# Preparing the last stage's weights in the loop of the stage before, through device memory

**Profiler page.** One profiled execution on the slowest core, in us unless ns is written; L12 is line 12 of the kernel. 1 busy time (PEld: TensorE's weight loads), 2 busy tenths in 40 slices (PEclk: granted clock), 3 DMA queues, 4 the chain that ended last, 5 costly groups with the idle time before them and its releaser, 6 DMA issues.

```text
span 990.0 us, 14685 instructions
## 1 busy us (share of the span) xinstructions
PE 957.6 (97%) x4204; PEld 781.7 (79%) x4204; DVE 773.8 (78%) x1187; ACT 599.7 (61%) x1077; POOL 637.5 (64%) x491
## 2 busy tenths in 40 slices
PE   8799999999999999999998999999999999999997
PEld 6586888888888888878766788888888888888886
DVE  4778989989989899999677776766767667676675
ACT  4555544543544444445677667767777776776765
POOL 4005877776877868789576756756666675665552
PEclk9899999999999999999999999999999999999999
DMA  9651001010000010200210110020011011001001
GB/s 363 247 135 48 17 12 43 1 52 0 11 42 0 11 52 2 107 6 11 94 44 21 43 43 1 1 83 1 1 42 43 1 43 42 0 0 42 0 0 42
DMA packets 19795, 43.19 MB, mean 44 GB/s; under 512 B 7322, under 2 KB 14114, under 8 KB 18978
## 3 DMA queue, kind: packets, MB, share of 16 engines
q1 hardware_dynamic: 18308, 35.63, 10.3%
q0 software_dynamic: 1440, 7.02, 1.9%
HBM read 30.27 MB, written 12.37 MB: 43 GB/s over the span
## 4 chain that ended last, share of the span: by engine, by line
PE 44%; DVE 5%; issue 4%; ACT 3%; DVEq 0%; ACTq 0%
PE bank L1109 18%; PE bank L1127 7%; PE bank L1129 7%; PE bank L1128 7%; PE bank L1051 2%; DVE rem L849 2%; DVE gv L857 1%; ACT sn L605 1%; PE bank L1084 1%; PE bank L1085 1%; PE bank L1083 1%; ACT rnd L598 1%; DVE w2b L819 1%; DVE yo L867 1%; ACT gh L613 0%
## 5 line engine op out<-in xcount | busy, mean ns | idle before, releaser
L367 POOL TENSOR_TENSOR gl<-gv,gh 128x502 fp32r<-128x502 f32 x189 | 244.7, 1306 | 185.6 <-ACT gh L613 185.6
L351 POOL TENSOR_TENSOR al<-act_,ah 128x502 fp32r<-128x502 f32 x144 | 188.8, 1332 | 7.4 <-ACT ah L527 7.4
L346 POOL TENSOR_TENSOR act_<-gate,val 128x502 f32<-128x502 f32 x72 | 115.2, 1600 | 113.7 <-DVE val L778 113.5
L857 DVE TENSOR_TENSOR gv<-sn,bank 128x502 f32<-128x502 f32 x192 | 129.8, 676 | 54.4 <-ACT sn L605 52.5
L849 DVE SCALAR_TENSOR_TENSOR rem<-rnd,bank 128x502 f32<-128x502 int32 x192 | 125.6, 674 | 56.2 <-ACT rnd L598 55.9
L613 ACT ACTIVATE gh<-gv 128x502 fp32r<-128x502 f32 x192 | 118.5, 617 | 79.7 <-DVE gv L857 77.2
L605 ACT ACTIVATE sn<-rem 128x502 f32<-128x502 f32 x192 | 119.1, 621 | 63.5 <-DVE rem L849 63.5
L527 ACT ACTIVATE ah<-act_ 128x502 fp32r<-128x502 f32 x144 | 89.4, 625 | 109.1 <-PE bank L1085 44.9
L1127 PE MATMUL bank<-gh,wo 128*128 128x502 f32 x384 | 150.9, 393 | 4.3 <-DVE yo L867 1.7
L1129 PE MATMUL bank<-gh,wo 128*128 128x502 f32 x384 | 149.7, 390 | 0.0
L1128 PE MATMUL bank<-gl,wo 128*128 128x502 f32 x384 | 149.5, 389 | 0.0
(11 more groups left out here) (144 smaller groups left out, 1775.1 us busy)
## 6 DMA issues: line engine op xcount, KB each, us to landing
xin<-xq SPq DMA_DIRECT2D x6, 1032.0 KB, 7.9
x_d<-xr SPq DMA_DIRECT2D x6, 1004.0 KB, 3.8
xr<-x_d SPq DMA_DIRECT2D x6, 1004.0 KB, 4.9
out<-yo SPq DMA_DIRECT2D x10, 502.0 KB, 2.8
tev<-tev_d POOLq DMA_DIRECT2D x6, 756.0 KB, 9.2
wraw<-w SPq DMA_DIRECT2D x6, 512.0 KB, 7.1
todd<-todd_d POOLq DMA_DIRECT2D x3, 752.0 KB, 8.4
pre<-w SPq DMA_DIRECT2D x8, 256.0 KB, 2.6
```

The costliest lines, as they stand in the source:

```text
L351: nc.gpsimd.tensor_tensor(al[:, f % 2, s, :], act_[:, s, :], ah[:, f % 2, s, :].bitcast(F32), ALU.subtract).then_inc(a_lo, 1)
L367: nc.gpsimd.tensor_tensor(gl[:, e, :], gv[:, e, :], gh[:, e, :].bitcast(F32), ALU.subtract).then_inc(g_lo, 1)
L857: nc.vector.tensor_tensor(gv[:, e, :], sn[:, e % 2, :], bank_of(q, (C11, C12, C22, CHAIN)[e]), ALU.mult).then_inc(gvs, 1)
```

**Old kernel.**

| what | value |
|---|---|
| time, median of 3 runs | 993.27 us (992.95 to 993.43) |
| the profiled execution, its own time / span in the trace | 991.85 us / 990.0 us |
| TensorE (PE) busy | 957.6 us, 97% |
| VectorE (DVE) busy | 773.8 us, 78% |
| GpSimd (POOL) busy | 637.5 us, 64% |
| ScalarE (ACT) busy | 599.7 us, 61% |
| moved by DMA | 43.19 MB, mean 44 GB/s |

**Reference program.**

```python
def reference(x, moe_w_gate, moe_w_val, moe_w_out, moe2_w_in, moe2_w_out):  # x: (2, 3008, 256) f32
    X = np.fft.fft(np.fft.fft(x, axis=1), axis=2)
    x = X.real.reshape(6016, 256)
    gate = 1 / (1 + np.exp(-(x @ moe_w_gate)))     # 256 x 1536
    x = (gate * (x @ moe_w_val)) @ moe_w_out       # 1536 x 256
    h = x @ moe2_w_in                              # 256 x 2048
    return (h * np.cos(h)) @ moe2_w_out            # 2048 x 256
```

**Patch.** All eight packets of `w2` and all of `wo2` are now prepared in chunks 1 to 4 of the gated stage, two of each per chunk. Packets 0 to 3 of `w2` still go straight to their places; packets 4 to 7 and all of `wo2` go to a temporary tile (`w2t`, `wot`), from there to device memory, and are read back once their places are free. The block sums (`combine_w`) move from VectorE to GpSimd. At the edge between the stages ScalarE waits for `outs1` in two steps instead of one and does one rounding later, and the evacuation `evac_c(p - 1, 1)` on VectorE and one remainder at the very end change places with their neighbours.

```diff
+    w2_d = nc.dram_tensor("w2_d", [QN - EARLY, P, 2 * WOP], F32).ap()
+    wo2_d = nc.dram_tensor("wo2_d", [QN, P, 4 * D], F32).ap()
...
+    raw_o = put("raw_o", R + 3104, [2, 2, D])
+    w2t, wot = put("w2t", R + 29544, [2 * WOP], F32R), put("wot", R + 31336, [2, 2, D], F32R)
...
-        def load_w2(i):
-            if i > EARLY:
-                sp.wait_ge(w2_lo, i - 1)
-            elif i:
-                sp.wait_ge(w2_lo, min(i, EARLY - 1))
+        def load_w2(c, k):
+            if c == 1:
+                sp.wait_ge(o1_lo, NO)
             else:
-                sp.wait_ge(o1_lo, NO)
-            sp.dma_start(pre[:, slot_of(i), 0:4, :].rearrange("p a n -> p (a n)"), w2[i]).then_inc(w2_in[slot_of(i)], 16)
+                sp.wait_ge(w2_lo, 2 * c - 3 + k)
+            sp.dma_start(pre[:, k, 0:4, :].rearrange("p a n -> p (a n)"), w2[c - 1 + EARLY * k]).then_inc(w2_in[k], 16)
+
+        def spill_w2(c):
+            sp.wait_ge(w2_lo, 2 * c)
+            sp.dma_start(w2_d[c - 1], w2t[:, :].bitcast(F32)).then_inc(w2_out, 16)
+            sp.wait_ge(w2_out, 16 * c)
 
         def load_wo2(i):
-            if i >= 2:
-                sp.wait_ge(o2_lo, i - 1)
-            if i == 6:
-                sp.wait_ge(evens_v, G1)
-            sp.dma_start(raw_o(i), wo2_in.rearrange("(t p) n -> p t n", p=P)[:, 2 * i:2 * i + 2, :]).then_inc(o2_in[i % 2], 16)
+            sp.dma_start(raw_o[:, i % 2, :, :], wo2_in.rearrange("(t p) n -> p t n", p=P)[:, 2 * i:2 * i + 2, :]).then_inc(o2_in[i % 2], 16)
+
+        def spill_wo2(i):
+            sp.wait_ge(o2_lo, i + 1)
+            sp.dma_start(wo2_d[i], wot[:, :, :, :].rearrange("p l t n -> p (l t n)").bitcast(F32)).then_inc(o2_out, 16)
+            sp.wait_ge(o2_out, 16 * i + 16)
+
+        def reload_w2(fp):
+            for l in range(2):
+                sp.dma_start(w2b[fp - EARLY][l][:, :].bitcast(F32), w2_d[fp - EARLY, :, l * WOP:(l + 1) * WOP]).then_inc(w2_back[fp - EARLY], 16)
+
+        def reload_wo2(i):
+            sp.dma_start(wo2[i][:, :, :, :].rearrange("p l t n -> p (l t n)").bitcast(F32), wo2_d[i]).then_inc(o2_back[i], 16)
 
         def spill(c):
             sp.wait_ge(y1_ev, 4 * c + 4)
             sp.dma_start(x1_d[:, c * 4 * NC:(c + 1) * 4 * NC], xr[:, :, :].rearrange("p a n -> p (a n)")).then_inc(x_out, 16)
 
-        for c in range(EARLY):
-            load_w2(c)
-            spill(c)
-        load_w2(EARLY)
-        load_w2(EARLY + 1)
+        load_w2(1, 0)
+        load_w2(1, 1)
         load_wo2(0)
-        load_wo2(1)
+        for c in range(1, PCH - 1):
+            spill(c - 1)
+            spill_wo2(2 * c - 2)
+            load_wo2(2 * c - 1)
+            if c < EARLY:
+                load_w2(c + 1, 0)
+            spill_wo2(2 * c - 1)
+            if c < EARLY:
+                load_wo2(2 * c)
+            spill_w2(c)
+            if c < EARLY:
+                load_w2(c + 1, 1)
         sp.wait_ge(bv, (PCH - 1) * T1)
         sp.wait_ge(x_out, 16)
         sp.dma_start(xr0[:, :, :].rearrange("p a n -> p (a n)"), x1_d[:, 0:4 * NC]).then_inc(x_back, 16)
         spill(PCH - 2)
-
+        for i, tiles in ((0, 3), (1, 6), (2, 6)):
+            sp.wait_ge(outs1, (PCH - 1) * T1 + tiles)
+            reload_wo2(i)
+        sp.wait_ge(t_lo, OPS)
+        reload_w2(6)
+        sp.wait_ge(outs1, (PCH - 1) * T1 + 9)
+        reload_wo2(3)
+        sp.wait_ge(bv, G1)
+        reload_w2(7)
+        sp.wait_ge(evens_v, G1)
+        for i in (6, 7):
+            reload_wo2(i)
+        sp.wait_ge(a_lo, 2 * G1)
+        for fp in (4, 5):
+            reload_w2(fp)
+        sp.wait_ge(outs1, G1)
+        for i in (4, 5):
+            reload_wo2(i)
 
         def reload(p):
             sp.wait_ge(t_lo, OPS * p)
             sp.dma_start(xr[:, :, :].rearrange("p a n -> p (a n)"), x1_d[:, bass.ds(p * 4 * NC, 4 * NC)]).then_inc(x_back, 16)
 
-        load_wo2(2)
-        load_wo2(3)
         spill(PCH - 1)
         sp.wait_ge(x_out, 16 * PCH)
         reload(1)
-        load_wo2(4)
-        load_wo2(5)
-        load_w2(6)
-        load_wo2(6)
-        load_w2(7)
-        load_wo2(7)
...
-        def wo2_lo(i):
+        def wo2_lo(i, k):
             pool.wait_ge(o2_hi, i + 1)
-            nc.gpsimd.tensor_tensor(wo2[i][:, 1, :, :], raw_o(i), wo2[i][:, 0, :, :].bitcast(F32), ALU.subtract).then_inc(o2_lo, 1)
+            nc.gpsimd.tensor_tensor(wot[:, 1, :, :], raw_o[:, k, :, :], wot[:, 0, :, :].bitcast(F32), ALU.subtract).then_inc(o2_lo, 1)
+
+        def combine_w(c, k, part):
+            one, n = lambda j: pre[:, k, j, :], 2 * c - 1 + k
+            if part == 0:
+                pool.wait_ge(w2_in[k], 16 * c)
+                nc.gpsimd.tensor_tensor(one(4), one(0), one(3), ALU.add).then_inc(w2_s1, 1)
+                nc.gpsimd.tensor_tensor(one(6), one(1), one(0), ALU.subtract).then_inc(w2_s3, 1)
+            else:
+                pool.wait_ge(w2_s1, n)
+                nc.gpsimd.tensor_tensor(one(5), one(4), one(1), ALU.subtract).then_inc(w2_s2, 1)
+                pool.wait_ge(w2_s2, n)
+                nc.gpsimd.tensor_tensor(one(7), one(2), one(5), ALU.subtract).then_inc(w2_s4, 1)
...
             for f in range(T1):
                 low(c, f, False)
+                if f in (2, 3, 6, 7):
+                    combine_w(c, f // 6, (f == 3) + (f == 7))
+                if f in (4, 9):
+                    wo2_lo(2 * (c - 1) + f // 9, f // 9)
...
-            if last and f in (7, 10):
-                wo2_hi(f // 10)
-            if f == 7 and not first and not last:
-                turned_hi(c - 1, w2a[:, bass.ds((c - 1) * 2 * WOP, WOP)])
-
-        def wo2_hi(i):
-            act.wait_ge(o2_in[i % 2], 16 * (i // 2) + 16)
-            nc.scalar.activation(wo2[i][:, 0, :, :], raw_o(i), ACT.Copy).then_inc(o2_hi, 1)
-
-        def turned_hi(i, dst):
-            act.wait_ge(w2_s2, i + 1)
-            act.wait_ge(w2_s4, i + 1)
-            nc.scalar.activation(dst, pre[:, slot_of(i), 1:8, :].rearrange("p a n -> p (a n)"), ACT.Copy).then_inc(w2_hi, 1)
+            if not first and not last:
+                if f in (2, 7):
+                    wo2_hi(c, f // 7)
+                if f == 5:
+                    block_hi(c, 0, w2a[:, bass.ds((c - 1) * 2 * WOP, WOP)])
+                if f == 9:
+                    block_hi(c, 1, w2t[:, 0:WOP])
+
+        def wo2_hi(c, k):
+            act.wait_ge(o2_in[k], 16 * c)
+            nc.scalar.activation(wot[:, 0, :, :], raw_o[:, k, :, :], ACT.Copy).then_inc(o2_hi, 1)
+
+        def block_hi(c, k, dst):
+            act.wait_ge(w2_s2, 2 * c - 1 + k)
+            act.wait_ge(w2_s4, 2 * c - 1 + k)
+            nc.scalar.activation(dst, pre[:, k, 1:8, :].rearrange("p a n -> p (a n)"), ACT.Copy).then_inc(w2_hi, 1)
...
-            elif e == 0:
-                act.wait_ge(outs1, G1)
+            elif e in (0, 2):
+                act.wait_ge(outs1, G1 - 1 + e // 2)
...
-            if first and 2 <= q <= QN - EARLY + 1:
-                if q == 2:
-                    act.wait_ge(a_lo, 2 * G1)
-                turned_hi(EARLY - 2 + q, w2b[q - 2][0][:, :])
...
-            round_of(g, q, 2)
             if new:
                 evac_b(PCH - 1)
+            round_of(g, q, 2)
...
-            if f in (4, 5) and not first and not last:
-                combine_w(c - 1, f - 4)
-            if f == 9 and not first and not last:
-                turned_lo(c - 1, w2a[:, bass.ds((c - 1) * 2 * WOP, WOP)], w2a[:, bass.ds((c - 1) * 2 * WOP + WOP, WOP)])
+            if not first and not last:
+                if f == 6:
+                    block_lo(c, 0, w2a[:, bass.ds((c - 1) * 2 * WOP, WOP)], w2a[:, bass.ds((c - 1) * 2 * WOP + WOP, WOP)])
+                if f == 10:
+                    block_lo(c, 1, w2t[:, 0:WOP], w2t[:, WOP:2 * WOP])
...
+        def block_lo(c, k, hi, lo):
+            dve.wait_ge(w2_hi, 2 * c - 1 + k)
+            nc.vector.tensor_tensor(lo, pre[:, k, 1:8, :].rearrange("p a n -> p (a n)"), hi.bitcast(F32), ALU.subtract).then_inc(w2_lo, 1)
...
                 remainder(g - 1, q - 1, 3)
+                if not first and q == 1:
+                    evac_c(p - 1, 1)
                 value(g - 1, q - 1, 3)
-            if not first and q == 1:
-                evac_c(p - 1, 1)
             dve.wait_ge(m_p5, g + 1)
...
-        remainder(G2 - 1, QN - 1, 3)
         dve.wait_ge(g_lo, 4 * G2 - 3)
         back_lo(G2 - 1, 1)
+        remainder(G2 - 1, QN - 1, 3)
...
-                pe.wait_ge(o2_lo, q + 1)
+                pe.wait_ge(o2_back[q], 16)
...
-            if first:
-                pe.wait_ge(w2_lo, q + 1)
+            if first and q < EARLY:
+                pe.wait_ge(w2_lo, 2 * q + 1)
+            elif first:
+                pe.wait_ge(w2_back[q - EARLY], 32)
```

More of the change, by code:

```diff
@@ L49 @@
 LOS = {3: (0,), 4: (1,), 5: (2,), 6: (3, 4), 7: (5, 6)}
-WO2_AT = {1: (2, 3), 2: (4,), 3: (5,), 4: (6,), 6: (7,)}
 TURN = float(np.nextafter(np.float32(2 * np.pi), np.float32(0)))
@@ L120, in build @@
     yo = put("yo", R, [2, HALVES, NC])
```

(27 more changed lines are left out.)

**Effect.** Change in run time: -1.5%.

The changed kernel took 977.95 us (median of 4 runs, 977.92 to 978.87) against 993.35 us for the kernel before on the same chip. The ratio is 0.9847, with a 95% interval of 0.983 to 0.9864. The forecast was 986.3 us with a range from 983.7 us: the direction was right and the gain twice as large as forecast, outside the range.

The account below looks back on a forecast made before the run. TensorE was taken to bound the kernel, busy 957.6 of 990.0 us. First pass, edge and transfer queue summed as 993.3 - 7 - 0.5 + 0.5 = 986.3 us, range 983.7 to 990.0.

Parts of the forecast that it names:

- The main cause: First pass of the last stage: preparation absent from later passes stands in the chain of waits; removing it gives minus 7 us.
- 7 for the first pass: Last stage, 490 to 550 us: TensorE idle 1.64 + 2.11 + 3.18 = 6.9 us, expected to go, minus 7 us.
- 0.5 for the edge: Just before the last stage, 470 to 490 us: new waits may give back 0.5 of 1.9 us idle on TensorE.
- the queue of transfers: Edge between stages: some 4.7 MB of reloads ahead of the activations' spill and reload, plus 0 to 1 us.
- The term that was missed: Later passes of the last stage: said to lose about 0.3 us in 100, with no gain entered in the sum.
- 6 to 9 us more for GpSimd: Gated stage's loop: eight small sums and two 128x512 low parts per chunk, where GpSimd is idle 18 of 70 us.
- a relief of about 3 us for VectorE: Gated stage's loop: VectorE loses four sums of up to 1370 ns and gets one more low part of 2162 ns.
- The rule of the bursts: Gated stage's loop: TensorE took the old bursts on VectorE without idling, so nothing was expected there.
- The slack that was 5 us: Edge: activations' reload lands about when its first reader starts (498.1 us before), where 5 us were to spare.

**Why the prediction was wrong.**

**The main cause, and it was named rightly.** The prediction said that the first pass of the last stage loses time to preparation that later passes do not have, and that without it the pass would run like them. The gain comes mostly from taking the preparation of the late `w2` packets out of the first pass of the last stage. With this part alone the kernel took 981.08 us against 991.57 for the kernel before, timed beside it, and the first pass fell from 92.65 to 82.89 us; with the whole change it fell to 82.11 us, which is the length of the later passes (82.04 to 82.12 us). Once `w2` is gone the rest of the first pass is 0.56 us on its first step, which moves only in kernels that have the new waits and the moved rounding at the edge, and 0.2 us for `wo2`.

**How 7 us became 14.0.** The forecast added up to 7 us: 7 for the first pass, 0.5 for the edge, less 0.5 for the queue of transfers. The two spans differ by 14.0 us. Of the difference of 7, 3.0 are the first pass (10.0 without its first step), 2.8 a reorder in the later passes, 0.5 the queue, which cost nothing, and 0.4 and 0.2 the tail and the stages before, which no run ties to the change.

**The term that was mis-sized: 7 us were put down for it, and it measured 10.** The prediction added up the time in which TensorE was shown idle, 1.64 + 2.11 + 3.18 us in three slices of 20 us. That undercounts: a matmul is shown as 390 ns long, while in a full stretch one starts every 228 ns (the median in the changed kernel from 490 to 550 us), so the shown spans overlap, and a gap between two starts is seen as idle only by what exceeds the overlap of some 160 ns. The counts in the same three slices, from 490 to 550 us, come nearer. They show 80 + 76 + 71 = 227 matmuls in 60 us, where a full TensorE makes 60 / 0.228 = 263: 36 missing, 8.2 us, and that is still low, as each slice counts those that reach in across its edge. By start times 221 matmuls began in this window and 263 after the change: 42 more, 9.6 us. Simplest of all, the trace of the kernel before had the answer as a difference of steps: its first pass took 92.65 us and its later ones 82.6, that is 10.0 us.

This is how the wait looks in a quad. In the kernel before TensorE waited from 455 to 560 us for (in total, times, longest):

```profile
PE bank L1109 <- DVE gv L857: 4.1, 5, 1.0
PE bank L1109 <- DVE bank L883: 3.4, 4, 1.8
PE bank L1127 <- ACT xr L535: 1.4, 1, 1.4
```

Here `gv` is the product of the sine with the value in the bank. The next fence is VectorE in order of time in the kernel before, around the last of the four low parts of the first pass; the one behind it is the same place in a quad of the changed kernel (start, us, what).

```profile
543.95 0.68 DVE L857 TENSOR_TENSOR gv<-sn,bank 128x502 f32<-128x502 f32 x1 [0.31 <-ACT sn L605]
544.54 2.19 DVE L819 TENSOR_TENSOR w2b<-pre,w2b 128x896 fp32r<-128x896 f32 x1
546.65 0.66 DVE L849 SCALAR_TENSOR_TENSOR rem<-rnd,bank 128x502 f32<-128x502 int32 x1
548.01 0.68 DVE L857 TENSOR_TENSOR gv<-sn,bank 128x502 f32<-128x502 f32 x1 [0.69 <-ACT sn L605]
```

```profile
545.37 0.68 DVE L878 TENSOR_TENSOR gv<-sn,bank 128x502 f32<-128x502 f32 x1 [0.31 <-ACT sn L649]
545.97 0.67 DVE L870 SCALAR_TENSOR_TENSOR rem<-rnd,bank 128x502 f32<-128x502 int32 x1
547.41 0.68 DVE L878 TENSOR_TENSOR gv<-sn,bank 128x502 f32<-128x502 f32 x1 [0.77 <-ACT sn L649]
```

From one product to the next it takes 4.06 us with the low part between them and 2.04 us without. The sine on ScalarE waits for the remainder, and TensorE waits for the product, which frees its bank. The step behind this low part was 11.97 us and is 10.27 us now. VectorE is busy for some 80% of these slices, so it has the room on average; but its chain of remainder, sine and product had no room for 2.19 us in one piece.

How the 10 us divide was not tried part by part, but the steps of the kernel with `wo2` alone taken out of the first pass show much of it. Against the changed kernel a step with four sums is 0.40 us longer (10.34 us), one with four sums and a high part on ScalarE 0.38 (10.64), one with a high part and a low part of 1.08 us 1.05 (11.31), and the one with the low part of 2.19 us 1.70 (11.97). So the high part shows no price of its own, and the low parts are dear. Taking `wo2` out had made the first pass 2.3 us shorter: in its second and third steps the last sum on VectorE, which had waited for a low part of `wo2` on GpSimd, took 0.29 us instead of 1.27, and the steps got 0.97 and 0.95 us shorter. Both steps with all three parts are 2.2 and 2.0 us longer, and in them one sum took 1.25 and 1.05 us instead of 0.29, beside a low part on GpSimd. The low part of 2.19 us itself began 0.04 us after a low part on GpSimd and ended 0.95 us after it; the three others began 0.03 to 0.04 us before theirs and took 1.08 us, while the one on GpSimd took 2.20 us instead of 1.28. Moving the sixteen sums to GpSimd shortened the first pass by 2.6 us, but TensorE then waited 4.0 us for GpSimd, so this figure does not give their price.

**The term that was missed: 2.8 us for the evacuation moved by one place.** The prediction saw that later passes lose about 0.3 us in 100, and left both this loss and the reorder that removes it out of its sum. With the reorder alone the kernel before got 2.6 us faster (0.9974, 0.9965 to 0.9983). With it undone the span of the changed kernel was 978.9 us against 976.1, and only the step from the second to the third quad of the later passes had changed, from 10.00 us to 10.56 to 10.59. The waits of TensorE in the later passes of the kernel before showed it, in the groups for the back product (what, then in total, times, longest, from 560 to 960 us):

```profile
PE bank L1127 <- DVE yo L867: 1.7, 5, 0.3
```

Five waits of 0.3 us, one per later pass. The same undercount applies: each wait, shown as 0.34 us, cost 0.57 us in the step from the second to the third quad. The evacuation, which copies results out of the banks, now runs before the product, and in the changed kernel this view shows no wait of TensorE from 560 to 960 us.

**The loop took the new work for nothing, as forecast, but one of the reasons given was no reason.** The prediction counted 6 to 9 us more for GpSimd, idle for 18 us in 70, and a relief of about 3 us for VectorE; VectorE went from 64.26 to 61.53 us in 70, 2.7 less. It then added that TensorE had taken the old bursts on VectorE without idling. The chunks did stay at 65.3 to 65.7 us. What let them was that the sums went to GpSimd: with the sums on VectorE at the same tiles the four chunks took 68.7 to 70.5 us and the kernel 994.47 us, 0.3% slower than before. The rule of the bursts would have passed that kernel too. VectorE has 61 to 64 us of work in 70 in the loop, and a small sum costs it some 1.36 us there, beside a busy GpSimd; two of the four took 0.29 us each on VectorE in the first pass. On GpSimd three of the four take 0.47 us and one 0.64:

```profile
L840 DVE TENSOR_TENSOR w2t<-pre,w2t 128x896 fp32r<-128x896 f32 x4 | 8.7, 2164 | 0.0
L840 DVE TENSOR_TENSOR w2a<-pre,w2a 128x896 f32 x4 | 8.7, 2164 | 0.0
```

```profile
L367 POOL TENSOR_TENSOR wot<-raw_o,wot 128x512 fp32r<-128x512 f32 x8 | 10.4, 1302 | 0.0
L379 POOL TENSOR_TENSOR pre<-pre 128x128 f32<-128x128 f32 x8 | 5.1, 642 | 0.6
...
L377 POOL TENSOR_TENSOR pre<-pre 128x128 f32<-128x128 f32 x8 | 3.8, 471 | 0.0
L374 POOL TENSOR_TENSOR pre<-pre 128x128 f32<-128x128 f32 x8 | 3.8, 470 | 0.0
L373 POOL TENSOR_TENSOR pre<-pre 128x128 f32<-128x128 f32 x8 | 3.7, 468 | 0.0
```

These are groups of the changed kernel from 100 to 450 us, on VectorE and on GpSimd. GpSimd's addition, 26.8 us in four chunks or 6.7 us per chunk, is within the 6 to 9 us that were forecast. The Trainium skill, SBUF — State Buffer, section "SBUF: two separate sides", says that a VectorE operation with both inputs in SBUF and a GpSimd operation that reads SBUF hold one shared pair of ports in turn, each for its whole length. The traces agree: with the sums put back on VectorE all 32 took 1.24 to 1.38 us, each ending 0.15 us after the instruction of GpSimd that it met. The page Perfetto Trace Analysis of the Trainium skill, section "Optimizing Scalar/DVE Operations", warns that moving work between these two engines might not help for that reason. Here it was worth 15.9 us in the four chunks: a small sum took mostly 0.47 us on GpSimd, and some 1.36 us on VectorE, where it had to wait for GpSimd.

**The transfers at the edge were forecast rightly, at 0 to 1 us, and cost nothing.** Transfers issued in the changed kernel from 460 to 520 us (size, time to landing):

```profile
w2b<-w_d SPq DMA_DIRECT2D x8, 448.0 KB, 6.0
wo<-wo_d SPq DMA_DIRECT2D x5, 512.0 KB, 7.5
x_d<-xr SPq DMA_DIRECT2D x1, 1004.0 KB, 9.2
```

The spill of the activations landed 9.2 us after it was issued instead of 3.8, and the read that waits for it was issued at 491.1 us and landed 4.8 us later, at 495.9. Its first reader on ScalarE started at 496.0 us, that is 1.55 us into the third quad, the same as before, and the third and fourth quads take 10.26 us each. The slack that was 5 us is down to some 0.1, but the path did not get longer. The reloads ahead of the spill were 6.3 MB (eight of 448 KB and five of 512), and not the 4.7 MB of the prediction; that it cost nothing was close.

**What to carry to other kernels.**

To size the idle time of TensorE, count the starts of matmuls against a full stretch of the same kernel, or take the steps between recurring instructions; shown idle time leaves out of every gap what the overlap of two matmuls covers, here 2.7 of 9.6 us. Preparation that sits between two steps of a tight chain can be dear even on an engine that is busy for 80%: here a low part of 2.19 us lengthened its step by 1.70 us. Moving it to an earlier loop paid here even with 15.7 MB of extra transfers. Where it goes, look at the engine's sum of work and at the price of the operation beside its neighbour there: the same small sums cost nothing on GpSimd and 15.9 us on VectorE. Look at that price in the place it leaves, too: most of what `wo2` cost in the first pass was a sum on VectorE that waited for GpSimd. And read every line of a diff that changes an order, since one such line was worth 2.8 us.

**What the runs showed of the hardware.**

- A 128x128 float32 sum with both inputs and its output on chip took from 0.29 us on VectorE in the first pass of the last stage to 1.36 us in the loop, where GpSimd was at work beside it, and 0.47 to 0.64 us on GpSimd itself. A low part of 128x896 on VectorE took 1.08 us at its quickest in the first pass, and 2.16 us in the loop of the kernel before.
- Such an operation on VectorE and an operation of GpSimd were made one after the other, whichever began first. With the block sums on VectorE all 32 sums ended 0.15 us after the GpSimd operation they met. In the first pass of the kernel before three low parts on VectorE began 0.03 to 0.04 us ahead of a low part on GpSimd, and that one took 2.20 us instead of 1.28; the fourth began 0.04 us behind, and took 2.19 us instead of 1.08 itself.
- In the Fourier stage TensorE's granted clock fell to 0.50 (1.2 GHz) once or twice in every run, for 3.4 to 6.8 us in all: from 34.0 to 40.9 us in the kernel before, from 34.6 to 38.0 and from 44.8 to 48.2 us in the changed one, from 14.7 to 18.1 us in the kernel with the evacuation alone. In the kernel before TensorE had been busy for 0.13 of the 2 us ahead of the fall. From about 51 us on it was full until after the last matmul in all of them. The gated stage started between 75.1 and 77.0 us from run to run, so two single runs can differ by 2 us for what happens there, while the steps between quads repeat to 0.1 us.
